# Attention in front of two expert layers: one addition and one inversion for all softmax sums of a pair, and the next pair's maxima first

**Profiler page.** How to read it: one execution, slowest core, us unless ns; L and a number is a source line. 1 busy time by engine, 2 the same in 40 slices (tenths; PEclk the granted TensorE clock), 3 DMA queues, 4 the chain that set the end, 5 groups by cost and what they waited for, 6 DMA issues and landing times.

```text
span 989.9 us, 16871 instructions
## 1 busy us (share of the span) xinstructions
PE 966.6 (98%) x6200; PEld 936.7 (95%) x6200; DVE 761.0 (77%) x1289; ACT 341.0 (34%) x861; POOL 309.6 (31%) x248
## 2 busy tenths in 40 slices
PE   8899889999999999999999999999999999999998
PEld 5688778999999999999999999999999999999998
DVE  6999986868767777667677678788787787777776
ACT  6688675444412222112122333433221221211111
POOL 5633544988810200000200577986002000000000
PEclk9999979999999999999999999999999999999999
DMA  6346437877797555576555687776975555765552
GB/s 239 100 147 212 145 120 262 317 288 279 266 359 288 193 211 223 217 297 231 192 208 225 225 307 290 264 265 252 334 272 222 199 191 196 259 239 223 201 192 85
DMA packets 41666, 228.55 MB, mean 231 GB/s; under 512 B 4354, under 2 KB 4732, under 8 KB 32380
## 3 DMA queue, kind: packets, MB, share of 16 engines
q1 hardware_dynamic: 41596, 227.62, 62.2%
HBM read 156.83 MB, written 70.78 MB: 230 GB/s over the span
## 4 chain that ended last, share of the span: by engine, by line
PE 80%; DVE 2%; issue 1%; ACT 0%; DVEq 0%
PE ps L1072 17%; PE ps L1070 17%; PE ps L1071 17%; PE ps L1079 10%; PE ps L1081 10%; PE ps L1080 10%; DVE b_mat L783 0%; DVE ps L859 0%; DVE h_mat L793 0%; ACT h_mat L673 0%; DVE y_sum L809 0%; DVE value L857 0%; DVE ps L854 0%; DVE gate L848 0%; DVE u L825 0%
## 5 line engine op out<-in xcount | busy, mean ns | idle before, releaser
L1070 PE MATMUL ps<-b_mat,a_mat 128*128 128x384 f32 x1008 | 337.2, 335 | 1.1 <-issue 1.0
L1071 PE MATMUL ps<-b_mat,a_mat 128*128 128x384 f32 x1008 | 336.7, 334 | 0.0
L1072 PE MATMUL ps<-b_mat,a_mat 128*128 128x384 f32 x1008 | 336.7, 334 | 0.0
L666 ACT ACTIVATE ps<-gate 128x768 f32<-128x768 f32 x72 | 58.8, 817 | 403.9 <-DVE gate L848 403.9
L1079 PE MATMUL ps<-h_mat,o_mat 128*128 128x384 f32 x576 | 193.0, 335 | 1.0 <-DVE h_mat L793 0.9
L1081 PE MATMUL ps<-h_mat,o_mat 128*128 128x384 f32 x576 | 192.5, 334 | 0.0
L1080 PE MATMUL ps<-h_mat,o_mat 128*128 128x384 f32 x576 | 192.4, 334 | 0.0
L1070 PEld LDWEIGHTS ps<-b_mat,a_mat 128*128 128x128 f32 x1008 | 189.2, 188 | 2.2 <-issue 1.6
L1071 PEld LDWEIGHTS ps<-b_mat,a_mat 128*128 128x128 f32 x1008 | 189.3, 188 | 0.0
L1072 PEld LDWEIGHTS ps<-b_mat,a_mat 128*128 128x128 f32 x1008 | 189.2, 188 | 0.0
L809 DVE TENSOR_TENSOR y_sum<-ps,y_sum 128x384 f32<-128x384 f32 x240 | 132.8, 554 | 64.0 <-PE ps L1081 64.0
(11 more groups left out here) (88 smaller groups left out, 1195.2 us busy)
## 6 DMA issues: line engine op xcount, KB each, us to landing
a_mat<-a_kept SPq DMA_DIRECT2D x48, 1792.0 KB, 7.5
a_kept<-a_mat SPq DMA_DIRECT2D x24, 1792.0 KB, 7.7
o_mat<-o_kept SPq DMA_DIRECT2D x48, 512.0 KB, 7.7
a_raw<-in_w_in SPq DMA_DIRECT2D x24, 512.0 KB, 3.7
o_kept<-o_mat SPq DMA_DIRECT2D x24, 512.0 KB, 3.9
qk_in<-in_qk_t SPq DMA_DIRECT2D x16, 576.0 KB, 4.7
x_raw<-activations SPq DMA_DIRECT2D x6, 1536.0 KB, 10.7
o_raw<-in_w_out SPq DMA_DIRECT2D x24, 256.0 KB, 2.9
```

The source lines that it names most:

```text
L666: nc.scalar.activation(both, gate[:], ACT.Sigmoid).then_inc(sig_done, 1)
L1070: nc.tensor.matmul(dst, w[:, 0, :], x[:, 0, :], start=(c == 0), stop=False)
L1071: nc.tensor.matmul(dst, w[:, 0, :], x[:, 1, :], start=False, stop=False)
L1072: last = nc.tensor.matmul(dst, w[:, 1, :], x[:, 0, :], start=False, stop=(c == 1))
```

**Starting point.**

- median of 3 executions: 991.08 us (989.4 to 997.89)
- profiled execution: its own time, its span: 991.68 us, 989.9 us
- busy over the span: TensorE (PE): 966.6 us, 98%
- VectorE (DVE): 761.0 us, 77%
- ScalarE (ACT): 341.0 us, 34%
- GpSimd (POOL): 309.6 us, 31%

**Computes.**

```python
def sm_attn(qq, kk, vv):
    s = scale * np.matmul(qq, kk.transpose(0, 1, 3, 2))
    s = s - np.max(s, axis=-1, keepdims=True)
    a = np.exp(s)
    a = a / (np.sum(a, axis=-1, keepdims=True) + 1e-09)
    return np.matmul(a, vv)
q_d = q.reshape(B, H, Sd, factor, D).mean(axis=3)      # k_d and v_d alike
...
out_up = np.repeat(sm_attn(q_d, k_d, v_d), factor, axis=2)
mask = np.abs(pos[:, None] - pos[None, :]) < factor
scores = np.where(mask, scale * np.matmul(q, k.transpose(0, 1, 3, 2)), -1000000000.0)
...                                                     # softmax with the same 1e-09, times v
x = (out_up + out_local)                                # then tokens x 512
x = (sigmoid(x @ w_gate) * (x @ w_val)) @ w_out
g = x @ moe2_w_gate
out = (silu(g) * (x @ moe2_w_val)) @ moe2_w_out
```

**Modification.** VectorE adds eps to the sums of all 14 groups at once and inverts them at once, and so waits for both signals of the exponentials (full and rest) before it normalises. The maxima of the next pair's full groups and their scaling stand ahead of both. The semaphore counts follow: one addition and one inversion for a pair in place of two.

```diff
-            def add_eps(u, rest, par):
-
-                dve.wait_ge(expd, 2 * u + (2 if rest else 1))
-                cols = columns(rest)
-                nc.vector.scalar_tensor_tensor(total_eps[:, par, cols], total[:, par, cols], EPS, repeats[:, cols],
+            def add_eps(u, par):
+
+                dve.wait_ge(expd, 2 * u + 2)
+                nc.vector.scalar_tensor_tensor(total_eps[:, par], total[:, par], EPS, repeats[:],
                                                ALU.add, ALU.mult).then_inc(eps_added, 1)
 
-            def invert(u, rest, par):
-                cols = columns(rest)
-                dve.wait_ge(eps_added, 2 * u + (2 if rest else 1))
-                nc.vector.reciprocal(inv[:, par, cols], total_eps[:, par, cols]).then_inc(inverted, 1)
+            def invert(u, par):
+                dve.wait_ge(eps_added, u + 1)
+                nc.vector.reciprocal(inv[:, par], total_eps[:, par]).then_inc(inverted, 1)
 
             def norm_local(u, a, b, par):
-                dve.wait_ge(inverted, 2 * u + (1 if b <= LA else 2))
+                dve.wait_ge(inverted, u + 1)
...
                 n, pn = u + 1, 1 - par
-                add_eps(u, False, par)
-                invert(u, False, par)
-                norm_local(u, 0, FULL, par)
-                norm_local(u, FULL, LA, par)
                 if after:
                     top_full(n, pn)
                     negate(n, False, pn)
-                add_eps(u, True, par)
-                invert(u, True, par)
+                add_eps(u, par)
+                invert(u, par)
+                norm_local(u, 0, FULL, par)
+                norm_local(u, FULL, LA, par)
                 norm_local(u, LA, LG, par)
                 norm_pooled(u, par)
```

**Effect.** New time over old: 0.997, so close to no change.

| | before | changed |
|---|---|---|
| median | 991.35 us (19 executions, 989.4 to 997.89) | 988.81 us (19 executions, 984.41 to 993.71) |
| profiled execution: its own time, its span | 991.68 us, 989.9 us | 991.86 us, 990.1 us |

The ratio of changed to before is 0.997, with a 95% interval of 0.9957 to 0.9982: 2.5 us, or 0.3%, less. The profiled execution of the changed kernel lies 3 us above its own median, so its span is no measure of the gain; it shows where time moved. Its mean granted clock of TensorE was 0.986, where the 19 executions of the changed kernel had 0.984 to 0.997; the profiled execution of the kernel before had 0.991.

What follows compares the result with a forecast made beforehand. The prediction took TensorE's idle time in attention as the bound: of 9.9 us of idle weight loads 3 to 5 us back, less up to 1 us, about 3 us of 991.08, so 988 us (984 to 992.5 in 8 of 10 cases).

Steps and rivals of the forecast that it cites:

- both terms: Attention: 3 to 5 us back from idle weight loads, and up to 1 us lost to the later normalisation.
- time can come back only where TensorE stands idle in attention: Attention stage: TensorE has hardly a gap in the quiet stretch; its weight loads wait 9.9 us for ScalarE's full-block exponentials.
- the 145 us of the prediction: Attention stage, about the first 145 us: only it changes; the two expert layers behind see at most an earlier start.
- the 0.35 us of saved instructions per pair: VectorE in 16 pairs: one addition and one inversion less, 0.16 and 0.19 us, worth little since VectorE waits for TensorE.
- a third to a half of the wait for the exponentials: TensorE's weight loads in attention: of 9.9 us idle, 3 to 5 us come back with the maxima ahead of the normalisation.
- the later normalisation: VectorE in attention: normalisation starts behind 1.17 us of maxima and scaling and the last exponentials, costing up to 1 us.
- the rest stays with the pairs in which VectorE itself is slow: Attention: what does not come back of the 9.9 us of idle weight loads remains in pairs with slow VectorE.
- The way to slower: Normalisation-TensorE-copy loop, all 16 pairs: 1.17 us of maxima less 0.35 us saved, 13 us, giving 1004 us; slower by over 1%: 0.04.

**Why the prediction was right.**

The prediction gave 988 us (984 to 992.5) and no change of over 1%; measured were 988.81 us and a ratio of 0.997 (0.9957 to 0.9982). The place of the gain and its mechanism were right. That the sum came so near (3 to 5 us back, up to 1 us lost) is in part luck, since both terms were too small and their errors offset each other. The main cause: VectorE takes the next pair's maxima before it normalises, so ScalarE's exponentials and TensorE's next scores no longer wait for a normalisation that GpSimd has held up. With the order alone changed the ratio was 0.998 (0.9968 to 0.9992); with the merging alone it was 1.0176. With GpSimd's work during attention cut to a few columns the old order took 979.05 us and the new one 980.57 us, so nothing of the gain was left.

Point by point:

- That time can come back only where TensorE stands idle in attention: right. In seven quiet pairs the changed kernel took 53.36 us (7.62 per pair, TensorE without a gap) and the kernel before 54.65 us. With TensorE busy throughout, no order on VectorE gets a quiet pair under 7.62 us, and old and new order both had that length once GpSimd was out of the way. Attention lasts longer than the 145 us of the prediction: the first expert matmul started at 155.74 us before.
- That the 0.35 us of saved instructions per pair are worth little: nothing of them is seen. VectorE's wait before the copy of the pooled output grew from 11.3 to 13.3 us, and the change stands at 0.997 against 0.998 with the order alone, with overlapping intervals.
- That a third to a half of the wait for the exponentials (9.9 us by the weight loads) comes back, less at most 1 us for the later normalisation: wrong in both sizes. From 0 to 165 us the matmuls' wait for those exponentials fell from 8.1 to 0.6 us, nearly all of it; their wait for the normalised groups rose from 1.4 to 8.0 us, where 1 us was allowed (between 20 and 200 us by 4.9 us). What is left of the two is 0.9 us. A third wait, which the sum didn't have, went too: 2.9 us for the copies of the turned groups. All in all TensorE's idle time ahead of the first expert matmul fell by 3.35 us (18.11 to 14.76), but that matmul started only 0.89 us earlier (154.85 against 155.74 us), since the engine worked 2.46 us longer (137.63 to 140.09) at a lower granted clock (0.95 and 0.91). So the profiled execution shows less than the 2.5 us between the medians.
- That the rest stays with the pairs in which VectorE itself is slow: right in the place. This is one of them in the changed kernel, in the timeline of VectorE, GpSimd and TensorE (start, duration, instruction, [idle before <- what ended it]; L720 normalises, L942 turns the normalised groups, L988 gathers v):

```profile
120.47 4.01 POOL L479 TENSOR_TENSOR x_raw<-x_raw 128x768 f32<-128x768 f32 x2
...
120.92 6.02 DVE L720 TENSOR_TENSOR p_loc<-p_loc,inv 116x488 f32<-116x488 f32 x3
...
122.94 0.61 PE L942 MATMUL ps<-consts,p_loc 116*122 116x116 f32 x4 [1.14 <-DVE p_loc L720]
...
125.06 0.61 PE L942 MATMUL ps<-consts,p_loc 116*122 116x116 f32 x4 [1.51 <-DVE p_loc L720]
125.51 2.26 PE L988 MATMUL ps<-vw_in,gather 122*72 122x128 f32 x12
```

  and in the kernel before the next pair's scores (L903), which waited there for the exponentials (L529):

```profile
126.91 0.70 PE L903 MATMUL ps<-consts_r 116*116 116x488 f32 x2 [1.75 <-ACT p_loc L529]
```

  Three normalisations that take 1.57 us in a quiet pair take 6.02 us under GpSimd's. The turns wait for them now, since the maxima went ahead; before, the maxima and all behind them did. The order decides which wait is seen; GpSimd makes it. That load is the larger sum: cutting it took 12.4 us off the kernel before (991.42 to 979.05), five times the gain of the change. Part of this is TensorE's clock: in three late pairs its mean went from 0.81 to 1.00.
- The way to slower, the maxima's time entering the loop of every pair: it did not come in the quiet pairs, since TensorE reaches the turns about 1 us after the normalisation begins and finds the first head's groups ready. A like loop exists, though. With the merging alone, the maxima left behind a normalisation that must wait for the last exponentials, every quiet pair took 8.9 us and the kernel 1008.2 us.

**What to carry to other kernels.**

Merging small instructions that wait for different signals moves all of them to the later signal: the merging alone, which was to save 0.35 us per pair, cost 16.8 us in the kernel until other work was put into the wait. When a reordering takes a wait off the list, look for the line that has grown, and ask which engine makes both; here it was a third engine whose operations stretched VectorE's. Then compare the expected gain with the period of the engine that is busy throughout, since a quiet pair cannot go under it.

**What the runs showed of the hardware.**

Operations of GpSimd stretch some of VectorE's and not others. Over the whole kernel before, the additions of eps (116x8 or 116x6) took 0.150 to 1.537 us and the scalings to the bias 0.165 to 1.576 us, both with two inputs in SBUF; the inversions, with one, took 0.191 to 0.205 us, and the maxima out of PSUM 1.160 to 1.175 us. GpSimd was busy for 5.84 us of the 6 us from 18 to 24 us, and an inversion in them still took 0.20 us. So where the maxima stand doesn't change their length, while a normalisation by 116x488 went from about 0.66 to 2.27 us. The Trainium skill, GPSIMD Engine Reference, section 1 (Specifications), says that GpSimd's SBUF interfaces are shared with VectorE, with contention for instructions in a 2-port perf mode or with two SBUF inputs. By that rule these are the instructions to be stretched, and the traces agree.

TensorE's granted clock differed between the two profiled executions in attention, and where it fell behind a wait, the work after the wait took longer too. Stretches of 6 us of before and then of the changed kernel (length; busy us and instructions of PE, PEld, DVE, ACT and POOL; granted clock; DMA share, GB/s):

```profile
18.00:24.00 6.00, 4.04 (x48) 2.94 (x47) 5.90 (x9) 6.00 (x26) 5.84 (x6) 1.00 0.10 35
```

```profile
18.00:24.00 6.00, 5.92 (x36) 5.09 (x34) 5.28 (x7) 4.12 (x14) 5.84 (x6) 0.53 0.09 32
```

At 0.53 TensorE ran at 1.2 GHz nearly throughout, and before it fell the engine had stood idle for 1.63 us waiting for the normalised groups. The twelve matmuls that gather v took 2.77 us there and 1.48 us at full clock. Over the first 50 us the clock was 0.97 before and 0.90 in the changed kernel, over 100 to 155 us 0.88 and 0.84. The Trainium skill, TensorE: Matmul & The Clock Gate, Part 1, has two levels, 1.2 GHz when idle and 2.4 GHz when busy, and the fall behind a wait agrees with it. Over the whole kernel the new order doesn't bring a lower clock: its 19 executions had 0.991 on average (0.984 to 0.997), and 27 executions of the kernel before, taken beside the experiments, 0.989 (0.984 to 0.993). Nor does the clock account for the gain: an estimate, a straight line of time over clock through both sets, puts the changed kernel 2.3 us lower at equal clock, with a standard error of 0.4 us. Whether the new order brings the lower clock of the first pairs, or these two executions differ by chance, stays open: no run held the clock fixed.
